# Moving the attention bursts of the two narrow tiles, reordering them, and a finer warm-up

### What is the reference?

```python
def _attn_ref(r, k, v, w, u):
    B, H, S, D = r.shape
    state = np.zeros((B, H, D, D), dtype=np.float32)
    y = np.zeros_like(r)
    for t in range(S):
        kt, vt, rt = (k[:, :, t], v[:, :, t], r[:, :, t])
        cur = np.einsum('bhd,bhe->bhde', u[None] * kt, vt)
        y[:, :, t] = np.einsum('bhd,bhde->bhe', rt, state + cur)
        state = w[None, :, :, None] * state + np.einsum('bhd,bhe->bhde', kt, vt)
    return y

def _moe_ref(x, w_gate, w_val, w_out):
    g = x @ w_gate
    silu = g * (1.0 / (1.0 + np.exp(-g)))
    return silu * (x @ w_val) @ w_out

def _moe2_ref(x, w_gate, w_val, w_out, rms_g):
    rms = np.sqrt(np.mean(x * x, axis=-1, keepdims=True) + 1e-06)
    return _moe_ref(x / rms * rms_g, w_gate, w_val, w_out)
```

### What does the change do?

The bursts of the first tile go from slots 3, 15, 27 to 3, 14, 25. Those that lead into and run in the second tile go from -1, 9, 18, 27 to -3, 7, 16, 25, and the one at the second tile's end from -1 to -3 (the others of the third tile stay). In the bursts that start before the third tile, the first half of level 0 stands ahead of the carried part, the second half of level 0 and the first half of level 1 stand between the two turns of the carried part, and the second half of level 1 stands behind `own`. GpSimd's work for chunk 2's sums and carried part and the keys of chunk 3's first two levels goes to one and two slots behind the first burst, and level 1's keys come earlier in the first tile. The three warm-up matmuls of 512 columns become twelve of 128. One load on the DMA queue is issued ahead of the others of its slot.

```diff
--- before.py
+++ after.py
@@ -285,11 +285,14 @@
 
 
 
-EARLIEST = (3, 15, 27)
+AHEAD = 2
+EARLIEST = (3, 14, 25)
+SECOND = (-3, 7, 16, 25)
+THIRD = (-3, 9, 18, 27)
 EVERY = (-1, 9, 18, 27)
 LOW_AT = {2 + _j: _s for _j, _s in enumerate(EARLIEST)}
 for _t in range(1, TILES1 - 1):
-    for _j, _s in enumerate(EVERY):
+    for _j, _s in enumerate({1: SECOND, 2: THIRD}.get(_t, EVERY)):
         LOW_AT[FIRST[_t + 1] + 1 + _j] = _t * SLOTS + _s
 UPPER = 0.65
 HIGH_AT = {_g: LOW_AT[_g] + int((LOW_AT[_g + 1] - LOW_AT[_g]) * UPPER) for _g in range(2, NCH)}
@@ -300,19 +303,35 @@
     return LOW_AT[g] + int((LOW_AT[g + 1] - LOW_AT[g]) * part)
 
 
+def carried_spot(g):
+    return LOW_AT[g] + FOR_SECOND["carried"] if g == BY_LEVELS else spot(g, FOR_CARRIED)
+
+
+def sums_spot(g):
+    return LOW_AT[g] + FOR_SECOND["sums"] if g == BY_LEVELS else spot(g, FOR_SUMS)
+
+
+def keys_spot(g, l):
+
+    if g == BY_LEVELS and l < FIRST_TWO:
+        return LOW_AT[g] + FOR_SECOND["scale"][l]
+    return spot(g, SOON if l == 1 and LOW_AT[g] < SLOTS else SCALE_K[l])
+
+
 
 
 
 MULTIPLY, DECAY, TAKE_LOW, SUM_STATE = (0.1, 0.2), 0, (0.05, 0.35), 0.4
 SUM_PAIRS, TAKE_BLOCK, SCALE_R = (0.4, 0.4), 0.5, (0.5, 0.55, 0.6, 0.65)
 FOR_CARRIED, FOR_SUMS, WEIGH, SCALE_K = 0.45, 0.3, (0.6, 0.97), (0.5, 0.8, 0.97, 0.97)
+
+FOR_SECOND = {"sums": 1, "carried": 1, "scale": (2, 2)}
+SOON = 0.5
 POOL_LATER = 1
 
 FIRST_SCALE = (1, 1, 2, 2)
 
-AHEAD = 2
-
-UP_FIRST = 3
+UP_FIRST = 12
 
 
 SUMS_SLOT = 1
@@ -892,6 +911,9 @@
             for t in range(TILES1 - 1):
                 for s in range(SLOTS):
                     at = t * SLOTS + s
+                    for u in range(0, GROUPS, 3):
+                        if MAKE_AT[u] - 3 == at:
+                            load_raw2(u // 3)
                     for g in range(2, NCH + 1):
                         if LOW_AT.get(g) == at:
                             if g + 1 < NCH:
@@ -906,8 +928,6 @@
                     if t and s == 8:
                         store(t - 1)
                     for u in range(GROUPS):
-                        if u % 3 == 0 and MAKE_AT[u] - 3 == at:
-                            load_raw2(u // 3)
                         if MAKE_AT[u] + 5 == at:
                             store_sums(u)
             store(TILES1 - 2)
@@ -1034,10 +1054,13 @@
                     return HALF
                 return HALF - (BLK << l) if l < LOW else NARROWEST
 
-            def level(g, l):
-                pe.wait_ge(r_scaled, LEVELS * g + l + 1)
-                pe.wait_ge(k_scaled, LEVELS * g + l + 1)
-                if l == 0:
+            def level(g, l, pairs=range(HP)):
+                if pairs[0] == 0:
+                    pe.wait_ge(r_scaled, LEVELS * g + l + 1)
+                    pe.wait_ge(k_scaled, LEVELS * g + l + 1)
+                if pairs[0]:
+                    pass
+                elif l == 0:
 
                     if g > 1:
                         pe.wait_ge(high_in, highs(g - 1))
@@ -1049,7 +1072,7 @@
                 elif l == FIRST_TWO and g >= SIZES[0]:
 
                     pe.wait_ge(low_in, FIRST_TWO * (g + 1))
-                for hp in range(HP):
+                for hp in pairs:
                     for c in range(2):
                         for slot in range(2):
                             rows = slice(slot * SLOT, (slot + 1) * SLOT)
@@ -1062,7 +1085,8 @@
                                 left = k_level[rows, at:at + early]
                             last = nc.tensor.matmul(level_out(g, l)[c * HALF:c * HALF + early, slot, hp, :], left,
                                                     r_level[rows, l, hp, c * 32:c * 32 + 32], start=True, stop=True)
-                last.then_inc(level_done, 1)
+                if pairs[-1] == HP - 1:
+                    last.then_inc(level_done, 1)
 
             def value(g, rows, place):
 
@@ -1302,7 +1326,7 @@
             pe.wait_ge(one_in, 1)
 
             for _ in range(UP_FIRST):
-                nc.tensor.matmul(ps_val[:, 0, :], pow_up[:, 0, 0:1].broadcast_to([P, P]), pow_up[:, 0, 0:1].broadcast_to([P, BANK]),
+                nc.tensor.matmul(ps_val[:, 0, 0:P], pow_up[:, 0, 0:1].broadcast_to([P, P]), pow_up[:, 0, 0:1].broadcast_to([P, P]),
                                  start=True, stop=True, skip_group_check=True)
             for l in range(LEVELS):
                 level(0, l)
@@ -1326,15 +1350,24 @@
                             sums(g)
                     for g in range(2, NCH + 1):
                         if LOW_AT[g] == t * SLOTS + s:
+                            narrow = LOW_AT[g] < AHEAD * SLOTS
+                            halves = (range(HP // 2), range(HP // 2, HP)) if narrow else ()
+                            for half in halves[:1]:
+                                level(g, 0, half)
                             if g > 2:
 
                                 pe.wait_ge(h_done, h_before(t, s))
                                 carried(g - 1, 0)
-                            for l in range(FIRST_TWO if g < NCH else 0):
+                            for l in range(FIRST_TWO if g < NCH and not narrow else 0):
                                 level(g, l)
+                            for half in halves[1:]:
+                                level(g, 0, half)
+                                level(g, 1, halves[0])
                             if g > 2:
                                 carried(g - 1, 1)
                                 own(g - 1)
+                            for half in halves[1:]:
+                                level(g, 1, half)
                         if g < NCH and HIGH_AT[g] == t * SLOTS + s:
                             for l in range(FIRST_TWO, LEVELS):
                                 level(g, l)
@@ -2221,16 +2254,19 @@
                             add_squares(k, 2)
                     at = t * SLOTS + s
                     for g in range(2, NCH):
-                        if spot(g, FOR_CARRIED) == at:
+                        if sums_spot(g) == at:
+                            for_sums(g)
+                        if carried_spot(g) == at:
                             for_carried(g)
-                        if spot(g, FOR_SUMS) == at:
-                            for_sums(g)
                         if g + 1 < NCH:
+                            for l in range(FIRST_TWO):
+                                if keys_spot(g, l) == at:
+                                    scale_k(g + 1, l)
                             for half in range(2):
                                 if spot(g, WEIGH[half]) == at:
                                     weigh_k(g + 1, half)
-                            for l in range(LEVELS):
-                                if spot(g, SCALE_K[l]) == at:
+                            for l in range(FIRST_TWO, LEVELS):
+                                if keys_spot(g, l) == at:
                                     scale_k(g + 1, l)
             for r in range(ROUNDS):
                 for q in range(TRIPLES):
```

### What does the profiler show before the change?

One profiled execution on the slowest core, in us unless ns is written; L12 is line 12 of the kernel. 1 busy time (PEld: TensorE's weight loads), 2 busy tenths in 40 slices (PEclk: granted clock), 3 DMA queues, 4 the chain that ended last, 5 costly groups with the idle time before them and its releaser, 6 DMA issues.

```text
span 970.8 us, 23913 instructions
## 1 busy us (share of the span) xinstructions
PE 949.8 (98%) x9426; PEld 789.3 (81%) x9426; DVE 666.2 (69%) x1074; ACT 404.6 (42%) x853; POOL 550.3 (57%) x441
## 2 busy tenths in 40 slices
PE   6989999999999999999999999999999999999998
PEld 4989988888888888888888888778888778888887
DVE  6887667576857756675425967788677799577670
ACT  5544333234333433433343545445633346344423
POOL 7798866566666666466242406688516788211134
PEclk9999999999999999999999999999999999999999
DMA  7654443435434343533242436443154341344201
GB/s 263 243 164 139 142 140 113 162 125 175 176 125 152 135 152 102 191 134 114 84 158 60 174 138 215 141 163 108 48 213 175 130 163 55 103 179 163 82 1 66
DMA packets 51360, 135.12 MB, mean 139 GB/s; under 512 B 7409, under 2 KB 10929, under 8 KB 51249
## 3 DMA queue, kind: packets, MB, share of 16 engines
q1 hardware_dynamic: 51248, 133.58, 39.7%
HBM read 107.30 MB, written 25.17 MB: 136 GB/s over the span
## 4 chain that ended last, share of the span: by engine, by line
PE 82%; POOL 7%; issue 5%; DVE 3%; DMA 1%; ACT 1%; SPq 0%; DVEq 0%; POOLq 0%; ACTq 0%
PE ps_down L954 8%; PE ps_down L955 7%; PE ps_down L956 7%; PE ps_val L954 6%; PE ps_val L955 6%; PE ps_val L956 6%; PE ps_gate L954 6%; PE ps_gate L955 6%; PE ps_gate L956 6%; PE ps_level L1063 4%; PE ps_level L1268 3%; PE ps_level L1270 3%; PE ps_level L1269 3%; PE ps_val L1268 1%; PE ps_val L1270 1%
## 5 line engine op out<-in xcount | busy, mean ns | idle before, releaser
L2068 POOL TENSOR_TENSOR h_lo<-h_raw,h_hi 128x512 fp32r<-128x512 f32 (+1 forms) x84 | 112.3, 1338 | 208.1 <-ACT h_hi L1380 199.3
L954 PE MATMUL ps_down<-h_hi,down_hi 128*128 128x512 f32 (+1 forms) x360 | 135.4, 376 | 0.8 <-POOL h_lo L2068 0.8
L955 PE MATMUL ps_down<-h_hi,down_lo 128*128 128x512 f32 (+1 forms) x360 | 132.6, 368 | 0.0
L956 PE MATMUL ps_down<-h_lo,down_hi 128*128 128x512 f32 (+1 forms) x360 | 132.6, 368 | 0.0
L1667 DVE TENSOR_TENSOR h_raw<-h_raw,ps_val 128x512 f32<-128x512 f32 (+1 forms) x84 | 51.1, 608 | 90.7 <-PE ps_val L956 88.6
L1380 ACT ACTIVATE h_hi<-h_raw 128x512 fp32r<-128x512 f32 (+1 forms) x84 | 48.0, 571 | 139.9 <-DVE h_raw L1667 139.9
L954 PE MATMUL ps_gate<-x_hi,up_weights 128*128 128x512 f32 (+1 forms) x252 | 94.5, 375 | 0.0
L954 PE MATMUL ps_val<-x_hi,up_weights 128*128 128x512 f32 (+1 forms) x249 | 90.4, 363 | 1.7 <-ACT y_last L1426 1.7
L955 PE MATMUL ps_gate<-x_hi,up_weights 128*128 128x512 f32 (+1 forms) x252 | 91.6, 363 | 0.0
L956 PE MATMUL ps_gate<-x_lo,up_weights 128*128 128x512 f32 (+1 forms) x252 | 91.6, 363 | 0.0
L955 PE MATMUL ps_val<-x_hi,up_weights 128*128 128x512 f32 (+1 forms) x249 | 90.1, 362 | 0.0
(11 more groups left out here) (296 smaller groups left out, 2366.2 us busy)
## 6 DMA issues: line engine op xcount, KB each, us to landing
ring<-sums_dram SPq DMA_DIRECT2D x72, 640.0 KB, 4.9
r_block<-in_r_blk_dram SPq DMA_DIRECT2D x22, 768.0 KB, 4.9
chunk_in<-in_a_t_dram SPq DMA_DIRECT2D x24, 512.0 KB, 3.7
chunk_in<-in_a_n_dram SPq DMA_DIRECT2D x22, 384.0 KB, 4.5
sums_dram<-sum_lo SPq DMA_DIRECT2D x24, 320.0 KB, 3.0
staging<-in_weights_dram SPq DMA_DIRECT2D x18, 384.0 KB, 4.0
raw<-in_blocks_dram SPq DMA_DIRECT2D x8, 576.0 KB, 5.9
sums_dram<-sum_hi SPq DMA_DIRECT2D x12, 320.0 KB, 2.4
```

The costliest lines, as they stand in the source:

```text
L954: nc.tensor.matmul(dst, w_hi, x_h, start=first, stop=False)
L955: nc.tensor.matmul(dst, w_lo, x_h, start=False, stop=False)
L956: return nc.tensor.matmul(dst, w_hi, x_l, start=False, stop=last)
L2068: nc.gpsimd.tensor_tensor(h_lo[:, f % 3, 0:WIDTH[t]], h_raw[:, f % 2, 0:WIDTH[t]], h_hi[:, f % 3, 0:WIDTH[t]].bitcast(F32), ALU.subtract). ...
```

### How long did it take before?

| | |
|---|---|
| median of 3 runs | 972.91 us (968.75 to 973.32) |
| profiled execution, its own time | 972.65 us |
| its span in the trace | 970.8 us |
| TensorE busy | 949.8 us (98%) |
| TensorE weight load busy | 789.3 us (81%) |
| VectorE busy | 666.2 us (69%) |
| GpSimd busy | 550.3 us (57%) |
| ScalarE busy | 404.6 us (42%) |
| mean DMA rate | 139 GB/s |

### Did it help?

Change in run time: +0.54%.

The changed kernel takes 977.84 us (median of five, 976.72 to 979.33), the kernel before 972.91 us (median of five, 968.75 to 973.87): a ratio of 1.0054, with a 95% interval of 1.0029 to 1.0079. It is slower by about 5 us. The profiled execution took 977.84 us, its span 976.0 us (970.8 before).

What follows compares the result with a forecast made beforehand. TensorE, almost always busy in the two 256-token tiles and the start, was taken as the bound. Gains 4.6 + 1.4 less 2.9 gave about 3 us, 969.8 from 972.9; predicted 969.5 us, between 963.5 and 974.5.

Steps and rivals of the forecast that it cites:

- Pauses pass straight to the end: In the two 256-token tiles and the start, every TensorE pause was said to reach the end, so the sum counts pauses.
- The waits for the result's copy at the tile ends go: At the tile ends, two val group waits for the copy out of its bank would be covered: 1.7 us.
- The late keys go: Keys of levels 0 and 1, late from GpSimd, cost 2.0 us in two waits; 1.8 us counted as going.
- The wait for the product at the burst for chunk 4 goes: The 1.1 us wait in h_raw goes, as burst 4 no longer stands behind a fresh val group.
- the one before it, at slot 14: The burst at slot 14 stands behind a fresh val group and may wait 0.5 us.
- The drops of the clock are halved: Granted clock drops behind pauses, 1.6 and 1.1 us, were counted as half going: 1.4 us gained.
- Four val groups wait for the copy behind the bursts: Bursts at first-tile slot 25 and second-tile 7, 16, 25: about 0.9 us each less 0.3, 2.4 us lost.
- The warm-up changes nothing: At the start, the warm-up ends at 5.2 us and the keys come at 6.9: no cost.
- has no cause that I can see changed: Said of the 1.4 us issue pause beside the second clock drop; given as the reason to count only half the drops.
- The strongest case against the forecast: Copies exposed at every burst, four times 0.9 us plus clock drops of 1.6, keys still late: about 979 us; slower, 0.09.

Runs made afterwards that it cites:

- both repaired: Changed kernel with the three wide warm-up matmuls back and chunk 5's r_block load waiting for chunk 4's upper levels: 972.04 us, 1.0010 to the kernel before.

### Why was the prediction wrong?

The prediction was 969.5 us, about 3 us of gain. The kernel came out 4.9 us slower. The main cause is one pause that the change put into TensorE's work at the end of the first tile: 3.27 us at 75.5 us. With both repaired and all else of the change kept, the kernel took 972.0 us, the time of the kernel before (972.0 in the same comparison). So the repairs bring back the loss; the 3 us of gain did not come with them.

Point by point:

- *Pauses pass straight to the end.* Right. In 18 of 19 kernels the difference to the kernel before at the third tile's third gate group was still there 250 us later, to 0.2 us; in one it had changed by 0.6 us.
- *The waits for the result's copy at the tile ends go* (1.7 us). Right, but they were seen to go without a loss elsewhere only together with the load of raw, moved ahead on the DMA queue. With the tile ends moved and that load left behind, VectorE waited 6.1 us for it and the kernel took 976.1 us; with it moved too, 971.1 us. The prediction never spoke of this edit.
- *The late keys go* (1.8 us). Right in the trace: no wait for the keys was left behind 26 us. In the total it could not be seen: with GpSimd's work back at its old spots the changed kernel took 977.1 us, the same within the spread.
- *The wait for the product at the burst for chunk 4 goes* (1.1 us). Half right: it waited 0.9 us for the block mask copy (a_mat) instead, and the one before it, at slot 14, now waited 1.0 us for the product; 0.5 had been counted there.
- *The drops of the clock are halved* (1.4 us). Wrong. The one at 68 us went, and another of the same size came behind the new pause, so that there were as many as before. The drop at 145 us was also read short: it begins at 143.8 us, ahead of the window that was read, and costs 1.7 us, not 1.1.
- *Four val groups wait for the copy behind the bursts, 0.6 us each.* Right: 2.6 us in four waits of 0.66, against 2.4 predicted.
- *The warm-up changes nothing.* By its own time, right: alone in the kernel before it left 971.8 us against 971.4. By its number of instructions, wrong: it moved 18 more matmul records ahead of everything, and in the changed kernel that was worth 3.5 us.
- Not in the sum at all: two waits of val groups for h_raw (0.9 us) and one of a burst for the state (0.6 us) came, one for the low part of h went (0.8 us), and the first gate group started 1.5 us later, against 0.5 us at the first level; the pauses marked issue before 26 us differ in every run and were not taken apart.

The step that failed is the sentence that the pause marked issue "has no cause that I can see changed". It had one: such pauses stand at fixed counts of instructions, and the change shifts both what stands at these counts and which loads run when the packet is due. They were left out of the sum as a constant, when they were its largest term. By the rows of the changed kernel the two of them and the slow stretches behind cost 3.3 + 1.6 and 1.9 + 1.7 us; the kernel before had 0.6 us and 1.4 us with 1.7 behind it.

The strongest case against the forecast had named the exposed copies, with 0.9 us and a drop of the clock for each, for about 979 us. The copies came, with 0.66 us, and none of them pulled the clock down: it stayed at 1.00 from 84 to 142 us. That its time lies near the measured one is chance.

What stays open: when the packet comes. At the places read in the two kernels it came 0.4 to 5.8 us behind the beginning of the block ahead, and up to 2.7 us behind where no data load ran at all (78.8 and 81.5 us in the changed kernel). Only for the pause at the first tile's end was one of its causes tested, and with that load out of the way it still came 3.3 us behind. Open is also why the clock falls behind one pause and not behind another of the same length. The pauses from one profiled execution of each kernel say nothing of how much they vary from one execution to the next.

### What carries over to other kernels?

Where a dense stream of short matmuls meets large loads, count the pauses marked issue as part of the kernel: find their place in instructions, see when the instruction queue's packet came, and keep a large load from being issued in the block of instructions ahead of a dense stretch; one wait on the load was worth about 3.5 us here (977.8 to 974.4 us). A change that adds or removes instructions far ahead shifts every such pause, so compare a variant with one that has the same number of instructions before believing that its idea cost or gained a few microseconds. And when a burst moves to another slot, look at what shares the slot on the DMA queue: the order there alone decided 4 us (1.0042 against 0.9999 of the kernel before).

### What did the runs show of the hardware?

- Instructions of TensorE come in packets of 16 KB, one for about 124 matmul records with their weight loads. Execution went on 2.2 to 2.8 us after the packet was seen, in all 38 pauses of 0.5 us or more at such a block's beginning in 20 kernels. So the pause is what is left of these 2.2 to 2.8 us, counted from the packet, when the block ahead has been used up: 3.27 us with a packet 5.8 us and a block of 4.9 us, 1.88 us with 1.2 and 2.1, none with 1.2 and 4.4.
- In the kernel before, the packet was seen 0.6 us behind TensorE's entry into the block ahead at 83.3 us, and 4.3 us behind it at 91.1 us, where loads ran; in the changed kernel 5.8 us behind it at 70.6 us, with the load of r_block in between, and 3.3 and 3.7 us with that load held back or cut to a quarter. But it was also 2.7 us behind at 78.8 us, with a DMA share of 0.00, so loads are not all of it. The Trainium skill, in "Runtime: NRT & Kernel Launch", section "Instruction fetch mechanics", says that instructions come in blocks of 16 KiB (256 instructions), which the sequencer fetches itself while it executes the ones before. The packet's size in this trace and the spacing of the pauses (about 248 records of both kinds) agree. It also calls the cost of a boundary "mostly hidden"; here it was 3.3 us at one, and the measurement decides.
- TensorE's granted clock went from 2.4 to 1.2 GHz (1.00 to 0.50) behind the pauses of 3.27 and 1.88 us of the changed kernel, and each drop cost 1.6 to 1.7 us. The length of a pause does not settle it: the clock stayed at 1.00 behind one of 2.73 us (the load of r_block two slots later), behind the two of 1.89 us with that load held back or cut to a quarter, and behind those of 1.44, 0.81 and 0.66 us.
